# Opening of a convolution and two feed-forward layers: where the second tile's convolution and layer 2's weight rounding are placed

**Profiler page.** One profiled execution on the slowest core, in us unless ns is written; L12 is line 12 of the kernel. 1 busy time (PEld: TensorE's weight loads), 2 busy tenths in 40 slices (PEclk: granted clock), 3 DMA queues, 4 the chain that ended last, 5 costly groups with the idle time before them and its releaser, 6 DMA issues.

```text
span 2271.6 us, 60959 instructions
## 1 busy us (share of the span) xinstructions
PE 2257.2 (99%) x25632; PEld 2162.4 (95%) x25632; DVE 1690.3 (74%) x1796; ACT 1220.2 (54%) x1454; POOL 31.1 (1%) x31
## 2 busy tenths in 40 slices
PE   8999999999999999999999999999999999999999
PEld 6899999999999999999999999999999999999999
DVE  7877777777777777777777777777777777777755
ACT  5555555555555555555555555555555555555544
POOL 5000000000000000000000000000000000000000
PEclk9999999999999999999999999999999999999999
DMA  5301011111111010110101101011111111010010
GB/s 128 73 18 33 16 32 32 24 24 21 28 32 31 17 32 16 32 32 16 32 16 32 32 17 31 16 32 32 25 23 22 27 32 32 16 32 19 21 25 15
DMA packets 310847, 66.56 MB, mean 29 GB/s; under 512 B 271904, under 2 KB 308768, under 8 KB 310816
## 3 DMA queue, kind: packets, MB, share of 16 engines
q1 hardware_dynamic: 310816, 66.10, 13.9%
HBM read 40.89 MB, written 25.17 MB: 29 GB/s over the span
## 4 chain that ended last, share of the span: by engine, by line
PE 97%; DVE 2%; ACT 0%; issue 0%; SPq 0%; DMA 0%; DVEq 0%; ACTq 0%
PE py L528 23%; PE ph L405 20%; PE py L522 20%; PE ph L418 16%; PE ph L407 6%; PE py L520 5%; PE ph L420 5%; PE py L530 2%; DVE g L801 1%; DVE g_lo L810 0%; PE py L517 0%; PE py L525 0%; DVE conv L850 0%; PE py L432 0%; ACT act L606 0%
## 5 line engine op out<-in xcount | busy, mean ns | idle before, releaser
L522 PE MATMUL py<-wout,g_hi 64*128 64x384 f32 x4096 | 1180.2, 354 | 0.0
L528 PE MATMUL py<-wout,g_hi 64*128 64x384 f32 x3968 | 1154.0, 355 | 0.0
L530 PE MATMUL py<-wout,g_lo 64*128 64x192 f32 x4096 | 1010.9, 247 | 0.0
L520 PE MATMUL py<-wout,g_lo 64*128 64x192 f32 x3968 | 983.4, 248 | 0.0
L606 ACT ACTIVATE act<-ph 128x1024 f32<-128x1024 f32 x512 | 520.4, 1017 | 679.9 <-PE ph L420 671.7
L530 PEld LDWEIGHTS py<-wout,g_lo 64*128 64x128 f32 x4096 | 766.6, 187 | 4.6
L522 PEld LDWEIGHTS py<-wout,g_hi 64*128 64x128 f32 x4096 | 753.6, 184 | 4.4
L520 PEld LDWEIGHTS py<-wout,g_lo 64*128 64x128 f32 x3968 | 743.5, 187 | 0.7 <-DVE g_lo L810 0.2
L528 PEld LDWEIGHTS py<-wout,g_hi 64*128 64x128 f32 x3968 | 731.4, 184 | 0.0
L810 DVE TENSOR_TENSOR g_lo<-g,g_hi 128x1024 fp32r<-128x1024 f32 x512 | 625.9, 1223 | 121.5 <-ACT g_hi L600 118.0
L803 DVE SCALAR_TENSOR_TENSOR g<-ph,act 128x1024 f32<-128x1024 f32 x256 | 312.7, 1221 | 217.2 <-ACT act L606 217.2
(11 more groups left out here) (108 smaller groups left out, 3551.1 us busy)
## 6 DMA issues: line engine op xcount, KB each, us to landing
x_squares<-in_x SPq DMA_DIRECT2D x256, 64.0 KB, 2.2
raw_in<-mid_dram SPq DMA_DIRECT2D x248, 64.0 KB, 2.3
mid_dram<-mid SPq DMA_DIRECT2D x32, 384.0 KB, 2.6
out_y<-raw_out SPq DMA_DIRECT2D x31, 384.0 KB, 2.7
raw_out<-in_moe_w_out SPq DMA_DIRECT2D x8, 384.0 KB, 4.6
raw_in<-in_moe_w_in SPq DMA_DIRECT2D x8, 256.0 KB, 3.7
raw_in<-in_moe_w_in SPq DMA_DIRECT2D x16, 128.0 KB, 3.8
conv<-mid_dram SPq DMA_DIRECT2D x8, 64.0 KB, 2.3
```

The lines of the kernel that those rows point to most:

```text
L520: nc.tensor.matmul(py[:, c_1, 0:channels], g_lo[high, s, toks_1], w[high, f, 0:channels], start=False, stop=False)
L522: nc.tensor.matmul(py[:, c_0, 0:2 * channels], g_hi[low, s, toks_0], w[low, f, :], start=start, stop=False)
L528: mm_1 = nc.tensor.matmul(py[:, c_1, 0:2 * channels], g_hi[high, s, toks_1], w[high, f, :], start=False, stop=stop)
L530: mm_0 = nc.tensor.matmul(py[:, c_0, 0:channels], g_lo[low, s, toks_0], w[low, f, 0:channels], start=False, stop=stop)
```

**Old kernel.**

| | us |
|---|---|
| median of three runs | 2273.14 (2273.05 to 2273.95) |
| profiled execution | 2273.42 |
| its span in the trace | 2271.6 |
| TensorE (PE) matmuls busy | 2257.2 (99%) |
| VectorE (DVE) busy | 1690.3 (74%) |
| ScalarE (ACT) busy | 1220.2 (54%) |
| GpSimd (POOL) busy | 31.1 (1%) |

**Task.**

```python
# _attn_ref: x (4, 4096, 192), weight (8 heads, 7 taps): causal convolution, one softmaxed filter per head
w = np.exp(weight - np.max(weight, axis=-1, keepdims=True))
w = w / (np.sum(w, axis=-1, keepdims=True) + 1e-09)
x_pad = np.concatenate([np.zeros((B, 6, D)), x], axis=1)
out = np.einsum('hk,bskhg->bshg', w, x_unf)         # x_unf: the 7 rows that end at s, 24 channels per head
# _moe_ref: w_in (192, 2048), w_out (2048, 192), then _moe2_ref with weights of its own
h = x @ w_in;  x = (h - np.tanh(h)) @ w_out
h = np.maximum(x @ w_in2, 0.0);  out = (h * h) @ w_out2
```

**Patch.** TensorE multiplies the constant square matrix by itself three times ahead of the first tile's convolution. That convolution of the last 64 channels has six taps on TensorE, three on either half of the partitions; its seventh is put in `conv` by ScalarE, and VectorE adds both halves. Tile 1 is convolved on VectorE alone, in the order that later tiles have (12 steps, four and eight at a time), with both first taps by ScalarE. ScalarE instead of GpSimd rounds the second quarter of layer 1's input weights. The four quarters of layer 2's weights are rounded and split at steps 8, 10, 12 and 17 instead of 7, 8, 10 and 12.

```diff
-        low_taps, high_taps = range((taps + 1) // 2), range((taps + 1) // 2, taps)
+        low_taps, high_taps = range(taps // 2), range(taps // 2, taps - 1)
-        second_steps = (steps - 1, steps, steps + 2, steps + 4)
+        second_steps = (steps, steps + 2, steps + 4, steps + 9)
...
+                elif n == 1:                                  # GpSimd, quarter 1 of layer 1's w_in
+                    pool.wait_ge(first_hi, 4)
...
-            def conv_rest(t):
-                pe.wait_ge(x_copied, (2, 4)[t])
-                pe.wait_ge(x_turned, (2, 3)[t])
-                if t:
-                    pe.wait_ge(rest_summed, t)
+            def conv_rest():
+                pe.wait_ge(x_copied, 2)
+                pe.wait_ge(x_turned, 2)
                 for k in low_taps:
+                    i = k + len(low_taps)
                     mm_0 = nc.tensor.matmul(early_rest[0], taps_square[low, k, :], x_turn[low, 1, k:k + TILE],
                                             start=k == 0, stop=k == low_taps[-1])
+                    mm_1 = nc.tensor.matmul(early_rest[1], taps_square[high, i, :], x_turn[high, 1, i:i + TILE],
+                                            start=k == 0, stop=i == high_taps[-1])
...
-            pe.wait_ge(taps_ready, 1)
+            pe.wait_ge(square_ready, 5)
+            for _ in range(3):
+                nc.tensor.matmul(early_rest[0], square, square.unsqueeze(1).to_broadcast([P, TILE // P, P]),
+                                 start=True, stop=True)
             pe.wait_ge(taps_square_ready, 1)
-            conv_rest(0)
+            conv_rest()
             first_of_hidden()
-            conv_rest(1)
...
                 sc.wait_ge(x_turned, 2)
+                first_tap(0, 1)
                 save_tails(0)
...
-            first_weights()
+            first_weights(0)
             round_in_main(0)
-            copy_early_rest(0)
             round_in_rest(0)
-            copy_second_rest()
+            first_weights(1)
             for j in range(2):
                 nonlinear(0, j, j)
-            round_g(0, 0, 0)
-            copy_early_rest(1)
-            round_g(0, 1, 1)
+            for j in range(2):
+                round_g(0, j, j)
...
                 if two == 2:
-                    copy_second_main()
+                    copy_x(1)
...
-            round_second_weights(0)
             round_of(1, step_1(1))
...
             def sum_early_rest(t):
-                ve.wait_ge(rest_copied, t + 1)
-                nc.vector.tensor_tensor(conv[:, 1], early_rest[1], conv[:, 1], ALU.add).then_inc(rest_summed, 1)
+                ve.wait_ge(x_copied, N_COPIED * (t + 1))
+                ve.wait_ge(first_rest, 2 * t + 2)
+                for i in range(2):
+                    if i:
+                        ve.wait_ge(rest_summed, 2 * t + 1)
+                    nc.vector.tensor_tensor(conv[:, 1], early_rest[i], conv[:, 1], ALU.add).then_inc(rest_summed, 1)
...
-            turn_x(1, 1)
             for j in range(2):
                 make_g(0, j, j)
-            low_g(0, 0)
-            sum_early_rest(1)
-            low_g(1, 1)
+            for j in range(2):
+                low_g(j, j)
             turn_x(1, 0)
+            turn_x(1, 1)
...
                 if two < 6:
-                    conv_steps(1, range(3 * (two // 2 - 1), 3 * (two // 2)))
-            low_second_weights(0)
+                    conv_steps(1, (range(4), range(4, N_CONV))[two // 4])
```

More of the change, by code:

```diff
@@ L161, in conv_ffn_ffn @@
         first_rest = sem("first_rest")
-        rest_copied = sem("rest_copied")
         rest_summed = sem("rest_summed")
@@ L200, in conv_before @@
         def conv_before(t):
-            return t * (taps - 1) if isinstance(t, int) and t < 2 else N_CONV * (t - 1)
+            return 0 if isinstance(t, int) and t == 0 else N_CONV * t - (taps - 1)
         def copied_before(t):
-            return 3 * t if isinstance(t, int) and t < 2 else N_COPIED * t - 2
+            return N_COPIED * t
         def mid_low(t):
@@ L372, in _ @@
                     pool.wait_ge(part_hi, copies)
+                if n:
                     nc.gpsimd.tensor_tensor(wi[:, 1:4:2, cols], raw_in[:, b], wi[:, 0:4:2, cols].bitcast(F32),
@@ L398, in into_hidden_a @@
                     pe.wait_ge(g_ready, n - 1)
-                if first_use:
+                if first_use and j % q_steps == 0:
                     pe.wait_ge(weights_ready[layer], W_PARTS * (j // q_steps) + 1)
@@ L621, in early @@
             def early(t):
-                return isinstance(t, int) and t < 2
+                return isinstance(t, int) and t == 0
             def copy_halo(t, part):
@@ L628, in first_tap @@
             def first_tap(t, part):
-                nc.scalar.activation(early_main if isinstance(t, int) and t == 0 else conv[:, part],
+                nc.scalar.activation(early_main if isinstance(t, int) and t == 0 and not part else conv[:, part],
                                      x_turn[:, part, halo:halo + TILE], ACT.Copy,
@@ L667, in copy_x @@
                 save_tails(t)
[L669 to L673, removed]
             def round_in_main(t):
@@ L684, in round_in_rest @@
                 if early(t):
-                    sc.wait_ge(rest_summed, t + 1)
+                    sc.wait_ge(rest_summed, 2 * t + 2)
                 copy(a_twin[0][:], conv[:, 1], in_rounded)
@@ L711, in copy_res, with first_weights @@
                 copy_low(step_2(t) + steps, res_low)
-            def first_weights():
-                sc.wait_ge(raw_in_loaded[0], 3 * DMA)
+            def first_weights(q):
+                sc.wait_ge(raw_in_loaded[q], 3 * DMA)
                 for part in range(2):
-                    copy(win[0][:, 2 * part, 0:q_cols], raw_in[:, 0, part], first_hi)
+                    copy(win[0][:, 2 * part, q * q_cols:(q + 1) * q_cols], raw_in[:, q, part], first_hi)
             def round_second_weights(q):
@@ L832, in turn_x @@
                     ve.wait_ge(tail_saved, t)
-                    if isinstance(t, int) and t < 3:
-                        ve.wait_ge(*(first_rest, 2 * t) if part else (conv_step, conv_before(t)))
+                    if isinstance(t, int) and t == 1:
+                        ve.wait_ge(*(first_rest, 2) if part else (conv_step, conv_before(1)))
                     else:
@@ L842, in conv_steps @@
                 for i in some:
-                    early = isinstance(t, int) and t < 2
+                    early = isinstance(t, int) and t == 0
                     part, tap = (0, i) if early else (i % 2, i // 2)
```

**Forecast.** TensorE sets the end, only the first 100 us can move, and there TensorE and VectorE are nearly tied. Terms -0.4 + 3.8 - 1.2 = +2.2 us gave 2275.3 us, range 2271.8 to 2278.3.

**Outcome.** New time over old: 1.0043, so close to no change.

The changed kernel took 2283.00 us (median of six, 2281.70 to 2284.51) against 2273.38 us: a ratio of 1.0043, 95% interval 1.0032 to 1.0054, 9.6 us slower. The profiled executions span 2282.0 and 2271.6 us, 10.4 us apart.

A forecast was written before the change was run, and what follows sets the result against it.

The forecast's parts named there:

- tile 1's convolution on VectorE: Opening, VectorE: growing from 6 steps to 12 gives back TensorE's gain; g of step 6 moves from 49.04 to near 52.3 us.
- The 3 to 4 us of idle time: TensorE, ahead of tile 1's first step: ready by 49.5 us, it waits for the g that comes near 52.3.
- The head start: Opening: step 2 comes about 2 us earlier, before VectorE's longer convolution of tile 1 eats it.
- The first tile's late products: TensorE, first tile: these products, at 18.01 us before, start some 1.5 us earlier.
- the first block of the convolution: VectorE, tile 1: three to four steps, +1.9 us at the slow rate; g of step 4 only about 0.4 us earlier.
- The second: VectorE, second block of tile 1's convolution: three to eight steps, 5 x 0.75 = +3.8 us.
- The constants: TensorE, ahead of the first convolution: three products fill an idle stretch and bring the full rate sooner (0.82 to 0.42 us a pass).
- The first quarter taken out of step 7: Layer 2's rounding: frees some 2 us of VectorE, removing about a microsecond of a later gap, -1.2 us in the sum.
- The last quarter at step 17: Layer 2's rounding: falls where VectorE has slack; no term in the sum.

**Why the prediction was wrong.**

The prediction put the time at 2275.3 us, within 2271.8 to 2278.3, and most of its chance (0.83) on a change under 0.2%. It was 2283.0 us against 2273.4, 0.43% slower than before. The direction was right; the size was not, since one mechanism was missed altogether and four terms were mis-sized. In the profiles the opening up to step 8 came 3.95 us later where 2.2 was forecast; steps 13 and 14 added 5.76 us and step 18 another 0.74, and both had been put at nothing. (`g` below is VectorE's result of a step, which TensorE needs two steps on.)

**Main cause, missed: the place of layer 2's rounding holds up a transfer.** Its second quarter moved from step 8 to step 10. The one DMA queue issues in program order; the loads of the last quarter wait for the buffers that this rounding frees, and the store of tile 0's result stands behind them. It was issued at 73.3 instead of 63.8 us (4.0 us of this are the delay that was there already, 5.6 us the queue's), took 5.4 instead of 3.0 us to land, and VectorE waited 3.8 us for the reload at step 13. That added 3.9 us, and TensorE's idle stretch from 83.3 to 88.4 us cost 1.8 us more: the granted clock fell to half, and a step pair's first products took 4.3 us from the first matmul to the nonlinearity instead of 2.4. This placement alone, in the kernel before, cost 5.8 us (2279.2 against 2273.4 us), of which its trace puts 0.7 us at step 17. With the transfer issued ahead of those loads, and no other edit, the changed kernel fell from 2283.0 to 2278.3 us. With the whole rounding put back to its old steps it fell to 2277.8 us. The prediction looked at this placement only as work on VectorE, and never asked what waits for the buffers that it frees.

**Second cause, seen but too small: tile 1's convolution on VectorE.** The prediction said that six steps more would delay `g` of step 6 from 49.0 to about 52.3 us; it came at 53.7. With those six steps cut to 8 columns, the transfer still issued ahead of the loads, the kernel went from 2278.3 to 2274.35 us, so narrowing them gives back 4.0 us, part of it perhaps the cost of a stretch at half clock behind the convolution: against the four shortest executions of the wide form the difference is about 3 us. The 3 to 4 us of idle time that the prediction put on TensorE ahead of tile 1's first step were 0.7 us there; 3.2 us came earlier, from 39.5 to 42.6 us, where TensorE waited for `g` of step 4. Two terms of that step failed.
- The head start was taken as 2 us at step 2 and was 1.3 us. The first tile's late products, those that need its last 64 convolved channels, were to begin 1.5 us earlier, and began at 17.96 instead of 18.01 us. TensorE was done with all else at 16.6 us and waited for VectorE's `a_rest`, the low part of these channels. This had taken 0.85 us before, and took 2.08 now, because it fell behind a GpSimd operation of 1.83 us. In the changed kernel and in the one without the constants it ended 0.55 us after GpSimd's operation did. The Trainium skill, in "SBUF — State Buffer", section "SBUF: two separate sides", calls the shared pair of ports of GpSimd and VectorE "an exclusive lock, not a bandwidth split", which holds against a VectorE operation with two SBUF inputs; these rows agree. But that start is from one execution of each kernel, and it scatters: where the opening up to there is the changed kernel's and only later parts differ, the late products began at 16.60, 17.19 and 17.09 us, and `g` of step 2 at 26.59, 27.16 and 27.06; with the opening of before it was 17.02 and 26.65 us in the kernel with the rounding's place alone, against 18.01 and 27.66. In the changed kernel's profile the chain to `a_rest` starts with layer 1's first weights, which ScalarE began to round at 11.36 us, against 9.99 to 10.58 in those three. So a head start of 2 us is not borne out, and 1.3 us is no firm size either.
- The 1.3 us were gone by the first block of the convolution, which began at 34.43 instead of 34.29 us. ScalarE now makes two first taps ahead of `g_hi`, and the two `g_lo` took 4.73 us instead of 4.01 beside GpSimd. The block itself grew by 1.45 us (7.01 against 5.56) where 1.9 was forecast. The second took 5.38 us for eight steps against 2.32 us for three, 3.1 us more and not 3.8: here the estimate was too high. So `g` of step 4 came 1.6 us later where 0.4 us earlier was forecast. The forecast's own terms, 2 us less 1.9, give 0.1 and not 0.4, and then 2.5 us in all and not 2.2.

**The constants bring nothing.** The three products of constants ahead of the first convolution did bring TensorE's full rate forward, as the prediction said: the passes on the taps run 0.43 us apart from 11.0 us on, against 0.85 us up to 12.5 without them. But they also held the passes up: these start at 10.13 us in the changed kernel and at 8.12 without the constants, and end at 13.3 and 13.5. In the run with the transfer issued ahead of the loads they ended at 12.1 us, and TensorE waited 1.40 us for `a_rest` all the same. The path then ran through VectorE and GpSimd. With the transfer issued ahead of the loads, the kernel took 2277.7 us without them against 2278.3 us with them, no difference that can be told.

**The first quarter taken out of step 7** was to return 1.2 us and returned 0.7 (from 4.65 to 3.95 us late). **The last quarter at step 17** was to fall where VectorE has slack, and cost 0.7 us. It frees a buffer too: ScalarE's copy of the layer's output goes into `raw_out` and waits until VectorE has split the last weights out of it (done at 110.42, copy at 110.50 us). VectorE's sum waits for the copy, the low part of `g` of step 17 stands behind the sum, and TensorE waited 0.51 us for it. With the four quarters at their old steps, `g` of step 18 starts 5.16 us after that of step 17, as before the change, and with the rounding's place alone changed 5.90 us.

**What the half clock cost, and what not.** In the changed kernel TensorE stood idle from 39.5 to 42.6 us and ran at half clock until 48.4. That cost next to nothing: VectorE set the pace up to 53.7 us, and TensorE had caught up by then. In the run without the constants the clock stayed full from 40 to 54 us, and `g` of step 6 came at 53.34 us, against 53.45 in the same kernel with the constants, where it was half from about 42 to 46 us. Behind step 13 TensorE was itself the next link, and the same half clock cost its full 1.8 us. The Trainium skill has the two states, 1.2 and 2.4 GHz, in "TensorE: Matmul & The Clock Gate", section "What's actually happening"; the granted clock of 0.50 and 1.00 in the windows agrees.

The parts add up: 4.7 us for the queue's order and 4.0 us for the added convolution come off one after the other, and the 2274.35 us that are left are 1.0 us over before, by the profiled spans 1.3 us: 0.7 us at step 17 and 0.6 us by step 8. That the latter is what the narrowed steps still cost is likely and was not shown.

**What to carry to other kernels.**

When work moves to a later step, follow the buffers that it frees through the DMA queue: in a queue that issues in order, a load that waits for a buffer holds up every transfer behind it, and here that was worth more (4.7 us back from the queue's order alone) than the later place cost otherwise (0.7 us at step 17). Where two engines are nearly tied, taking work from one and giving it to the other moves the end by what the second gains, and a faster engine elsewhere brings nothing until what it waits for is faster too. An operation on VectorE beside GpSimd has to be priced from rows where both run.

**What the runs showed that was not expected.**

- The granted clock can fall after an idle stretch is over, while TensorE works. With the transfer issued ahead of the weight loads, TensorE stood idle from about 53 to 54.7 us, and the clock was half from 56 to 59.4 us:

```profile
53.00:54.00 1.00, 0.00 (x0) 1.00 0.00 0
54.00:55.00 1.00, 0.27 (x2) 1.00 0.03 8
55.00:56.00 1.00, 1.00 (x10) 1.00 0.00 0
56.00:57.00 1.00, 1.00 (x8) 0.51 0.00 0
57.00:58.00 1.00, 1.00 (x8) 0.50 0.00 0
```

- The same idle stretch does not always do it. The changed kernel stood idle from 19.7 to 21.65 us and kept the full clock; with the rounding put back it stood idle from about 18.4 to 20.3 us, and the clock was half from 22 to 25 us. Of five traces with this opening, each with such a stretch of 1.9 us, the clock fell behind it in three.
- VectorE's convolution steps, which read two tiles in SBUF, took 1.75 us apiece, mostly beside GpSimd (7.01 for four) and 0.67 us alone (5.38 for eight), while `g`, which reads `ph` in PSUM and one tile in SBUF, took 2.36 us for two in both places.
